# Softmax weights transposed by eight full-height instructions per unit, in place of sixteen on row halves

## What was changed

A transpose is a matmul with the data as stationary operand and an identity as moving operand. Before, each transposes the 64 query rows of one block and one head, 64x96, into 96x64; block 0 lies on array rows 0 to 63, block 1 on rows 64 to 127, and they write to different PSUM banks. After, one transposes both blocks of a head, 128x96, into 96x128. The identity grows from two stacked 64x64 to one of 128x128, built with one GpSimd instruction fewer; the bank is now chosen by e in place of c; `at_sb` changes its order of axes to match, so that the copy on VectorE and the attention product read and write the same number of elements. The small tiles of the attention start 192 bytes lower, since the identity takes 256 bytes more per partition.

```diff
-        at_sb = [at("at_sb0", R_BS, [P, NC, 2, NP, QB], F32), at("at_sb1", R_VL + 20 * KB, [P, NC, 2, NP, QB], F32)]
+        at_sb = [at("at_sb0", R_BS, [P, 2, NP, NC, QB], F32), at("at_sb1", R_VL + 20 * KB, [P, 2, NP, NC, QB], F32)]
...
-        ends = {"attention": R_VL + 19 * KB, "all": R_MISC}
+        ends = {"attention": R_VL + 18 * KB + 2 * (MQ + MK), "all": R_MISC}
...
-        ident = small("ident", [P, QB], "attention")
+        ident = small("ident", [P, TQ], "attention")
...
             def transposes(n):
                 if n == 0:
-                    pe.wait_ge(ident_ok, 3)
+                    pe.wait_ge(ident_ok, 2)
                 if n >= 1:
                     pe.wait_ge(at_copied, n)
                 for e in range(2):
                     pe.wait_ge(normed, 2 * n + e + 1)
                     for p in range(NP):
-                        for c in range(NC):
-                            rows = slice(QB * c, QB * c + QB)
-                            at_q = (e * NP + p) * QB
-                            last = nc.tensor.transpose(psum[0:KEYS, 4 + c, at_q:at_q + QB],
-                                                       a_sb[rows, n % A_RING, e, p, :], ident[rows, :])
+                        last = nc.tensor.transpose(psum[0:KEYS, 4 + e, p * TQ:(p + 1) * TQ],
+                                                   a_sb[:, n % A_RING, e, p, :], ident[:, :])
                     last.then_inc(transposed, 1)
...
-                                v_sb[0:KEYS, s, c, 2 * p + e, :], at_sb[n % 2][0:KEYS, c, e, p, :],
+                                v_sb[0:KEYS, s, c, 2 * p + e, :], at_sb[n % 2][0:KEYS, e, p, c, :],
...
-                nc.vector.tensor_copy(at_sb[n % 2][0:KEYS, :, :, :, :].rearrange("p c e h q -> p c (e h q)"),
+                nc.vector.tensor_copy(at_sb[n % 2][0:KEYS, :, :, :, :].rearrange("p e h c q -> p e (h c q)"),
                                       psum[0:KEYS, 4:6, :]).then_inc(at_copied, 1)
...
             nc.gpsimd.affine_select(out=ident[:, :], in_=ident[:, :], compare_op=ALU.not_equal,
-                                    fill=1.0, base=0, pattern=[[-1, QB]], channel_multiplier=1)\
-                .then_inc(ident_ok, 1)
-            pool.wait_ge(ident_ok, 2)
-            nc.gpsimd.affine_select(out=ident[:, :], in_=ident[:, :], compare_op=ALU.not_equal,
-                                    fill=1.0, base=-QB, pattern=[[-1, QB]], channel_multiplier=1)\
+                                    fill=1.0, base=0, pattern=[[-1, TQ]], channel_multiplier=1)\
                 .then_inc(ident_ok, 1)
```

## The program it belongs to

```python
# attention: B, H, S, D = 2, 8, 768, 64; chunks of 32 queries
k_full = concat([mem_k, k[l_start:r_end]])        # 8 + up to 16 + 32 + 8 keys
scores = scale * (q_c @ k_full.T)
a = exp(scores - max(scores)); a = a / (sum(a) + 1e-9)
out_c = a @ v_full
x = out.transpose(0, 2, 1, 3).reshape(B, S, 512)
# first layer: d_ff 1024, halves u and v
h = gelu_tanh(x @ w_in); u, v = h[..., :512], h[..., 512:]
v_n = (v - mean(v)) / sqrt(var(v) + 1e-6) * g_ln
x = x + (u * (einsum('ts,bsd->btd', w_sg, v_n) + b_sg)) @ w_out
# second layer: d_ff 1024
h = relu(x @ w_in2); gate = sigmoid(conv3(h))
out = (h * gate) @ w_out2
```

## Where the time went without the edit

| what | value |
|---|---|
| time, median of 3 (lowest to highest) | 344.88 us (344.76 to 346.81) |
| span of the profiled execution | 342.6 us |
| mean granted TensorE clock over the span | 0.985 |
| TensorE busy with matmuls | 330.4 us, 96% |
| TensorE busy with weight loads | 298.6 us, 87% |
| VectorE, ScalarE, GpSimd busy | 52%, 46%, 35% |
| transposes (L507) | 192, first at 16.3 us, last at 102.5 us |
| transposes' share of the chain that ended last | 2% |

### Profiler output for the unedited kernel

One profiled execution on the slowest core, in us unless ns is written; L12 is line 12 of the kernel. 1 busy time (PEld: TensorE's weight loads), 2 busy tenths in 40 slices (PEclk: granted clock), 3 DMA queues, 4 the chain that ended last, 5 costly groups with the idle time before them and its releaser, 6 DMA issues.

```text
span 342.6 us, 6268 instructions
## 1 busy us (share of the span) xinstructions
PE 330.4 (96%) x2524; PEld 298.6 (87%) x2524; DVE 176.9 (52%) x257; ACT 158.9 (46%) x426; POOL 118.2 (35%) x130
## 2 busy tenths in 40 slices
PE   5789799999999999999999999999999999999997
PEld 4457687888888999999999999999999988888886
DVE  2465244444548747998453442699999981000000
ACT  3596467755744665200012223888898752010101
POOL 1674345433504888775337974000000000000000
PEclk9699899999999999999999999999999999999999
DMA  7986546651213000020002222101210001101111
GB/s 220 275 302 206 184 125 199 203 156 49 53 43 107 3 2 0 33 61 32 2 0 63 62 61 63 31 33 31 61 34 0 0 2 61 61 33 61 55 39 62
DMA packets 10893, 26.26 MB, mean 77 GB/s; under 512 B 1512, under 2 KB 1776, under 8 KB 10864
## 3 DMA queue, kind: packets, MB, share of 16 engines
q1 hardware_dynamic: 10856, 25.85, 24.5%
q10 hardware_dynamic: 8, 0.01, 0.0%
HBM read 22.70 MB, written 3.15 MB: 75 GB/s over the span
## 4 chain that ended last, share of the span: by engine, by line
PE 89%; POOL 5%; issue 3%; DMA 2%; SPq 0%; DVE 0%; ACT 0%; POOLq 0%
PE psum L419 82%; PE psum L521 3%; POOL a_sb L1007 2%; DMA qk_sb<-qk 2%; PE psum L490 2%; PE psum L507 2%; POOL wu_r L362 1%; POOL wv_r L362 1%; PE psum L477 1%; SPq L376 0%; ACT ob L976 0%; SPq L391 0%; SPq L375 0%; DVE wv_r L353 0%; DVE rinv L636 0%
## 5 line engine op out<-in xcount | busy, mean ns | idle before, releaser
L419 PE MATMUL psum<-y_r,i_hi 128*128 128x384 f32 x256 | 64.9, 334 | 0.0
L419 PE MATMUL psum<-sg_r,vn_r 128*128 128x384 f32 x288 | 50.1, 334 | 0.0
L419 PEld LDWEIGHTS psum<-sg_r,vn_r 128*128 128x128 f32 x288 | 49.9, 188 | 0.0
L419 PEld LDWEIGHTS psum<-y_r,i_hi 128*128 128x128 f32 x256 | 46.2, 188 | 0.0
L419 PE MATMUL psum<-y_r,i_lo 128*128 128x384 f32 x128 | 42.8, 334 | 0.0
L419 PE MATMUL psum<-x_r,wu_r 128*128 128x384 f32 x192 | 37.3, 346 | 2.5 <-POOL wu_r L362 2.0
L925 ACT ACTIVATE y_r<-yw 128x384 fp32r<-128x384 f32 x16 | 8.4, 526 | 61.6 <-DVE yw L735 61.6
L419 PEld LDWEIGHTS psum<-x_r,wu_r 128*128 128x128 f32 x192 | 33.2, 190 | 4.3 <-POOL wu_r L362 2.3
L419 PE MATMUL psum<-wv_r,x_r 128*128 128x512 f32 x144 | 36.7, 404 | 0.1
L1007 POOL TENSOR_TENSOR a_sb<-a_sb,rinv 128x384 f32<-128x384 f32 x24 | 19.9, 851 | 39.5 <-DVE rinv L636 39.5
L419 PE MATMUL psum<-gated_r,wo_r 128*128 128x384 f32 x192 | 33.4, 334 | 0.0
(11 more groups left out here) (89 smaller groups left out, 558.3 us busy)
## 6 DMA issues: line engine op xcount, KB each, us to landing
raw<-weights SPq DMA_DIRECT2D x37, 256.0 KB, 2.7
qk_sb<-qk SPq DMA_DIRECT2D x11, 640.0 KB, 5.5
v_sb<-v_win SPq DMA_DIRECT2D x12, 384.0 KB, 3.8
result<-ob SPq DMA_DIRECT2D x11, 256.0 KB, 2.0
qk_sb<-qk SPq DMA_DIRECT2D x2, 320.0 KB, 3.2
b_bc<-b_sg SPq DMA_DIRECT2D x1, 384.0 KB, 3.5
result<-ob SPq DMA_DIRECT2D x2, 128.0 KB, 1.7
mask_in<-masks ACTq DMA_DIRECT2D x1, 6.5 KB
```

The source lines that it names most:

```text
L419: last = nc.tensor.matmul(psum[0:m, bank, 0:n], stat(a, t), mov(b, t), start=(t == 0 and i == 0), stop=(t == tiles - 1 and i == 2))
```

## Forecast, written ahead of the run

The prediction took TensorE to bound the kernel from 38 us on. Ten units times 0.07 to 0.37 us, weighted toward the low end, gave +1.3 us: 346.2 us, range 343.9 to 349.4.

## Measured

The kernel needs nearly the same time, 0.42% more.

The time went from 344.27 us to 345.29 us (medians side by side on the chip). The ratio is 1.0042, with a 95% interval of 1.0024 to 1.0060: slower by 0.8 to 2.1 us, clear of noise and within 1%. The medians alone differ by 1.02 us; what follows goes by the ratio, which makes +1.45 us. The profiled execution spans 344.4 us at a mean granted clock of 0.990.

What follows compares the result with a forecast made beforehand.

Steps and rivals of the forecast that it cites:

- The path: TensorE's chain of waits from 38 us on: nearly the whole difference per unit reaches the end, in about ten of twelve units.
- The price of a new transpose: Cost of one of the eight new TensorE transposes, 128 moving columns on all rows: 81 ns or 118 ns.
- the low end: New transposes on TensorE at 81 ns each, eight in 0.65 us: 0.07 us more per unit.
- The 81 ns: New transpose on TensorE: 55 ns for 128 columns at the big products' rate, plus about 26 ns per instruction.
- The second case: Old transposes on TensorE ran side by side, 72 ns a pair; eight new ones take 0.95 us, 0.37 us more per unit.
- 0.07 to 0.37 us per unit: Added TensorE time for a unit's transposes, from 81 ns to 118 ns each; counted ten times, weighted toward the low end.
- a case that proved wrong: New transposes on TensorE cost 81 ns each by the big products' rate: 0.07 us more per unit.
- the case that proved true: Row halves ran side by side on TensorE before; a new transpose takes 118 ns, 0.37 us more per unit.
- The other side: TensorE halves never overlapped, fewer weight loads shorten gaps: 0.07 to 0.1 us less in twelve units, 343.8 us; no separate chance.

## Review

### Why the prediction was right, and where its steps were off

The prediction was 346.2 us, +1.3 us over the time before, and the measured change is +1.45 us (0.8 to 2.1). The direction and size were right; the way there had one mis-sized term and one term missing, and that the sum came so near is luck in part.

- **The main cause.** The kernel became slower because one transpose over all rows takes about as long as two pairs on row halves, for the work of one pair. Before, sixteen transposes of 64 columns ran two at a time, one on each row half of the array: 56 ns for a pair. A transpose over all rows moves 128 columns and takes 109 ns, so that eight of them need 763 ns from first to last where the eight pairs needed 437. With all sixteen half-height transposes put into one row half, first to last took 880 ns and the step of the pipeline 8.43 us against 7.99 us: the halves did run side by side before.
- **The path was right.** It was said that nearly the whole difference per unit reaches the end, since TensorE is busy all through that stretch. Doubling the eight transposes added 0.87 us to a step and about 10.4 us to the time, 12 steps' worth (10.5 to 13.3 by that run's interval); the prediction had counted ten of the twelve units as exposed. The chain of waits of the kernel after shows the transposes of the last nine units; for the first three, which lie before 38 us, the time alone speaks.
- **The price of a new transpose** was left between 81 ns (only the extra columns count) and 118 ns (the halves had run side by side), and the low end was favoured. 109 ns was measured. The 81 ns took the rate of the layers' products, 55 ns for 128 more columns; the transposes need 53 ns for 64 more (109 against 56 ns). The second case was the true one, and the evidence that was thought to leave it open, mean durations of 229 and 225 ns, could not decide: durations hold the pipeline's latency, while the starts of the records show pairs 3 to 4 ns apart. Its number was too high because 0.58 us was divided by eight pairs, 72 ns, though the pairs follow by 56 ns and the rest of the 0.58 us is waiting behind the first pair and behind the last.
- **The missing term: gaps where the height changes.** The prediction's sum let nothing change around the transposes. In fact the gap ahead of them shrank from 269 to 176 ns, that behind them from 146 to 28 ns, and the v tile became 9 ns shorter: 0.22 us per step. The second pair came late as well, 99 ns behind the first in place of 56; those 43 ns are part of the 437. When one pair of half-height transposes was added behind the eight full-height ones, the step rose by 0.35 us, with 203 ns ahead of the pair in place of 109 and 188 ns behind it in place of 28. Weight loads stand still there: they run ahead of the matmuls within one height, and not across the change. The Trainium skill says in TensorEngine Tiling (Array Packing), section Key Properties, that changing the tiling mode drains TensorE; this trace agrees in that the loads stop at the change and each change costs about 0.1 us; it does not show the array draining.
- **The sum.** +0.326 us from first to last transpose and -0.220 us of gaps make the 0.106 us by which the step rose (7.987 to 8.093 us). The forecast's 0.07 to 0.37 us per unit held it near the low end, but as the difference of two larger terms, of which it had only one. That is where luck comes in: the low end was favoured for a case that proved wrong, and the case that proved true, at its 0.37 us in ten units, would have made +3.7 us. In the two profiled executions, from the first transpose to the end of the attention, the kernel after took 1.71 us more: 0.61 us in the first four units, 0.73 us in the seven steps from the fifth unit to the last, 0.37 us in the last. The first part says little of the change, since it also holds how the clock and the first loads happened to fall in each execution: from 40 to 48 us the granted clock was 0.91 before and 0.79 after, and from there on 1.0 in both. Eleven steps at 0.106 us and the last unit make 1.54 us (an estimate, if every unit counts), beside the 1.45 us measured.
- **The last unit** lost 0.27 us more than the others: 0.37 us. Its attention product cannot start before ScalarE has freed a PSUM bank, and ScalarE comes behind VectorE's copy of the transposes, so that there the later end of the transposes counts in full and the shorter gap behind them brings nothing. Before, that path and the v tile ended nearly together (the product came 348 ns behind the last v product, 318 in other steps); after, the path ended later (541 ns). This was read from the traces and not tested by a run.
- **The other side**, that the halves never overlapped and fewer loads would make the kernel faster (343.8 us), is ruled out by the run with all transposes in one half. One part of it held: the gaps do shrink, but by the height and not by the number of loads (with the full-height transposes done twice the gaps stayed at 176 and 28 ns).

### What to carry to other kernels

Before two half-height matmuls are joined into one of full height, look at whether their records start together: if they do, the two halves already work side by side, and the joined one moves twice the columns for the same work. Against that stands the cost of changing height amid full-height work, here 0.26 us for going in and out (0.22 us around the transposes and the 43 ns by which the second pair came late). Each pair behind the first saves 53 ns over a joined instruction, so by these numbers the two forms would be even at about six pairs (an estimate, tested by no run); with eight the joined form lost. Read what a matmul costs from the distance between starts, and count the gaps on both sides as part of the group.

### What the hardware showed that was not expected

Each row half seems to work through its own instructions. With four transposes of block 0 ahead of four of block 1 in the program, the sixteen took 0.48 us from first to last. Starting strictly in the order of the program they would have needed thirteen turns of 56 ns in place of eight, about 0.72 us (an estimate from the 0.44 us of alternating halves). The starts fall into two sequences of about 56 ns each, the second 13 ns behind the first; read so, block 1 began before block 0's second transpose, which stands ahead of it in the program. The records do not say which half each belongs to. The order in the program cost 0.05 us, against 0.44 us when all stood in one half. A float32 transpose takes 56 ns for 64 moving columns on 64 rows and 109 ns for 128 on all rows at a granted clock of 1.0 (2.4 GHz), about two cycles per column at either height (56 ns x 2.4 / 64 is 2.1, 109 ns x 2.4 / 128 is 2.0); the products whose operands are stored as fp32r move 128 more columns in 55 ns, about one cycle per column.
